# A first Fourier stage in 64-row products: two row tiles, two PSUM banks per step, and a re-ordered input queue

## The chip, the core and the metric

The kernel runs on one core of one Trainium2 chip. The core has five instruction streams: TensorE (PE in the profile, with its weight loads shown apart as PEld), VectorE (DVE), ScalarE (ACT), GpSimd (POOL) and SyncE (SP), which here only issues transfers. TensorE writes to PSUM, eight banks of 128 partitions by 512 fp32; VectorE and ScalarE copy from there to SBUF. The metric is the device time of one execution, in microseconds (us); lower is better.

## The reference, cut to what is computed

```python
def reference(x, filt_r, filt_i, moe_w_in, moe_w_out, moe2_w_in, moe2_w_out):
    X = np.fft.rfft(x, axis=1)                     # x: (2, 3008, 256) float32
    Y = X * (filt_r + 1j * filt_i)[None]           # filters: (1505, 256)
    x = np.fft.irfft(Y, n=3008, axis=1).reshape(6016, 256)
    h = x @ moe_w_in                               # (256, 2048)
    x = np.maximum(0.01 * h, h) @ moe_w_out        # (2048, 256)
    r = np.maximum(x @ moe2_w_in, 0.0)
    return (r * r) @ moe2_w_out
```

## The kernel before

The sequence of 3008 is treated as 64 x 47 (padded to 64 x 48). The transform runs in stages: a 64-point transform over the first factor (function `over_n1`, the **first stage**), a transpose (`turn`), a 96-row product with a table that holds twiddles and the second factor's transform (`spectrum`), the filter (on VectorE and GpSimd), the inverse product (`inverse`), a store to and a re-load from DRAM in another order (`store_u`, `load_v`), and the last inverse product (`sequence`). Then come the two feed-forward layers, which take the rest of the time and which the change does not touch.

There is no scheduler. Each engine's program is written out in order, and semaphores join them (`wait_ge` on one engine, `then_inc` on another).

**First stage.** `X` holds 128 rows (64 sequence positions times 2) by batch `b` (2), by `m` (24), by 256 features. A product takes `X[:, b, m, 128 features]` as the stationary operand, 128 rows by 128 columns, and streams `DM[:, 0, :]`, a 128 by 128 table of which half the entries are zero, since the two halves of the rows don't mix. Four products (four `m`) fill one PSUM bank and make a step: there are 12 chunks `c` for each feature half `half`, so 24 steps and 96 products. Each float32 product appears in the trace as two matmuls and two weight loads. ScalarE copies half 0 from banks 4 and 5 (line 501), VectorE half 1 from banks 6 and 7 (line 697). The last four steps of half 1 (`LATE`) are put between the first calls of `turn` and `spectrum`.

**The loop after it.** For 32 units `i`, TensorE runs `turn(i+3)`, `spectrum(i+2)`, `inverse(i)` (lines 874, 885, 895). ScalarE copies the transposes (`turned`, line 505) and the inverse's result (`back`, line 513). VectorE multiplies with the filter in three instructions a unit (`filtered`, lines 712, 716, 719) and GpSimd adds the two parts (line 427, the tile YF); `inverse(i)` waits for that. Between these, GpSimd also forms and splits weights of the first layer (`wi_sums`, lines 343 to 349, and `wi_split`, line 355), which wait for the transfer into the tile WIF.

**The queue.** SyncE issues, in this order: 16 pieces of `X` (line 209), two filter blocks (`FL`, line 215), tables 0 to 3 (`TB`, line 221, which wait for half of the first stage, since `TB` lies where `X` lay), a filter block, tables 4 and 5, a filter block, the first layer-one weights (`WIF`, line 224), and then in the loop what each unit needs, with the store of the unit (line 232). `load_w1i(k+1)` stands after the store of units 6, 13 and 20.

Of the kernel before, what the change touches and what calls it, by code (L numbers as in the profile page):

```python
# [5 lines left out]
B, S, D, F = 2, 3008, 256, 2048  # L6
N1, N2 = 64, 47
NJ = N1 // 2
MH = (N2 + 1) // 2
# [19 lines left out]
def fft_mlp_kernel(nc, x, filt, dft, tab, w1i, w1o, w2i, w2o, out):  # L29
    f32, f32r = mybir.dt.float32, mybir.dt.float32r  # L30
    ALU = mybir.AluOpType
    ACT = mybir.ActivationFunctionType
# [14 lines left out]
    X = at("X", [128, B, MH, D], f32, 0)  # L47
# [40 lines left out]
    with ExitStack() as ctx:  # L88
        def sem(name):
            return ctx.enter_context(nc.semaphore(name))  # L90

        PS = ctx.enter_context(nc.psum_tensor("PS", [128, 8, 512], f32))

        dft_in = sem("dft_in")
        x_in = [[sem(f"x_in{b}{g}") for g in range(len(XG))] for b in range(B)]
        n1_ps = [sem(f"n1_ps{g}") for g in range(2)]
        n1_sb = [sem("n1_sb_act"), sem("n1_sb_dve")]
        ft_in = [sem(f"ft_in{g}") for g in range(FSLOTS)]
        tb_in = [sem(f"tb_in{u}") for u in range(NJ // 2)]
# [52 lines left out]
        PAIRS = NJ // 2  # L152
        UNITS = 2 * PAIRS
        CH = B * MH // 4

        WI_UNITS, WI_STEP = 4, 7
# [5 lines left out]
        X_START = [sum(XG[:g]) for g in range(len(XG))]  # L162
        CHUNKS = 4 * KU
        W2_IN = (0, 5, 6, 7)
        LATE = 4

        def pair_cols(p):

# [36 lines left out]
        def _(sp):  # L205
# [6 lines left out]
            def load_filter(f):  # L212
                if f >= FSLOTS:
                    sp.wait_ge(prod, 3 * 2 * (f - FSLOTS + 1))
                sp.dma_start(FL[:, f % FSLOTS, :, :], filt[:, f, :, :]).then_inc(ft_in[f % FSLOTS], 16)

            def load_table(u):
                if u in (0, PAIRS - 2):
                    for half in range(2):
                        sp.wait_ge(n1_ps[half], CH // 2 if u == 0 else CH // 2 + 1)  # L220
                sp.dma_start(TB[:, u, :, :], tab[:, u, :, :]).then_inc(tb_in[u], 16)

            def load_w1i(k):
                sp.dma_start(WIF[:, k, 0:4, :], w1i[:, k, :, :]).then_inc(wi_raw[k], 16)
# [16 lines left out]

            load_x(0)
            load_x(1)
            for f in range(2):
                load_filter(f)
            for u in range(4):
                load_table(u)
            load_filter(2)
            for u in range(4, 6):
                load_table(u)  # L250
            load_filter(3)
            load_w1i(0)
            for i in range(UNITS):
                if i + 6 < PAIRS:
                    load_table(i + 6)
                if i % 2 == 0 and i // 2 + FSLOTS < PAIRS:
                    load_filter(i // 2 + FSLOTS)
                store_u(i)
                if i % WI_STEP == WI_STEP - 1 and i // WI_STEP + 1 < WI_UNITS:
                    load_w1i(i // WI_STEP + 1)  # L260
                g = (i - PAIRS - 2) // 2
                if i % 2 == 0 and 0 <= g < MH // 4:
                    load_v(0, g)
                if i in (23, 25):
# [49 lines left out]
            for p in range(NP, 2 * NP - 1):  # L314
                c, w = pair_cols(p)
# [154 lines left out]
                if j < CHUNKS:  # L470
                    w2_sums(j)

        def n1_out(c, half):

            v = TT1[half][:, c // 6, :, :].rearrange("p j n -> p (j n)").rearrange("p (q m) -> p q m", m=MH)
            return v[:, :, 4 * (c % 6):4 * (c % 6) + 4]

        XB = (2, 3)
        YB, ZB = 1, 0
# [16 lines left out]
        def _(act):  # L496
            act.dma_start(DM[:, :, :], dft).then_inc(dft_in, 16)

            for c in range(CH):
                act.wait_ge(n1_ps[0], c + 1)  # L500
                nc.scalar.activation(n1_out(c, 0), PS[:, 4 + c % 2, :].rearrange("p (m q) -> p q m", m=4), ACT.Copy).then_inc(n1_sb[0], 1)

            def turned(i):
                act.wait_ge(s2_ps, i + 1)
                nc.scalar.activation(S2[:, i % 2, :, :, :].rearrange("p b j d -> p (b j d)"), PS[0:K2, (i + 1) % 2, :], ACT.Copy).then_inc(s2_sb, 1)
# [65 lines left out]
                    act.wait_ge(xf_t, 4 * p - 1)  # L571
                    nc.scalar.activation(XH[x][:, 6, 0:w], XT[x][:, 2, 0:w], ACT.Copy).then_inc(xf_hi, 1)

            for i in range(3):
                turned(i)
            for i in range(UNITS):
                if i + 3 < UNITS:
                    turned(i + 3)
# [112 lines left out]

        @block.vector
        def _(dve):
            def n1_copy(c):

                dve.wait_ge(n1_ps[1], c + 1)
                nc.vector.tensor_copy(n1_out(c, 1), PS[:, 6 + c % 2, :].rearrange("p (m q) -> p q m", m=4)).then_inc(n1_sb[1], 1)

            def filtered(i):

# [24 lines left out]
                dve.wait_ge(y_ps, c + 1)  # L725
                nc.vector.tensor_copy(y, ps).then_inc(y_done(c)[0], 1)

            for c in range(CH - LATE):
                n1_copy(c)
            n1_copy(CH - LATE)  # L730
            for i in range(2):
                n1_copy(CH - LATE + 1 + i)
                filtered(i)
            n1_copy(CH - 1)
            for i in range(UNITS):
                if i + 2 < UNITS:
                    filtered(i + 2)
# [110 lines left out]
        def _(pe):  # L848
            pe.wait_ge(dft_in, 16)

            def over_n1(c, half):
                b, m0 = c // 6, 4 * (c % 6)
                if c >= 2:
                    pe.wait_ge(n1_sb[half], c - 1)
                for k in range(4):
                    if half == 0 and m0 + k in X_START:
                        pe.wait_ge(x_in[b][X_START.index(m0 + k)], 16)
                    mm = nc.tensor.matmul(PS[:, 4 + 2 * half + c % 2, 128 * k:128 * k + 128],
                                          X[:, b, m0 + k, half * 128:half * 128 + 128], DM[:, 0, :], start=True, stop=True)
                mm.then_inc(n1_ps[half], 1)  # L860

            for c in range(CH):
                over_n1(c, 0)
                if c < CH - LATE:
                    over_n1(c, 1)

            def turn(i):

# [45 lines left out]
                                          DM[:, 1, 0:n], start=True, stop=True)  # L914
                mm.then_inc(y_ps, 1)

            over_n1(CH - LATE, 1)
            pe.wait_ge(n1_sb[0], CH)
            turn(0)
            over_n1(CH - LATE + 1, 1)  # L920
            spectrum(0)
            turn(1)
            over_n1(CH - LATE + 2, 1)
            spectrum(1)
            turn(2)
            over_n1(CH - LATE + 3, 1)
            for i in range(UNITS):
                if i + 3 == PAIRS:
                    pe.wait_ge(n1_sb[1], CH)
                if i + 3 < UNITS:  # L930
                    turn(i + 3)
                if i + 2 < UNITS:
                    spectrum(i + 2)
                if i >= UNITS - DRAIN:
                    sequence(i - UNITS + DRAIN)
                inverse(i)
# [116 lines left out]
def dft_tables():  # L1053
    import numpy as np

    def trig(num, den):

        num = num % den
        c, s = np.cos(2 * np.pi * num / den), np.sin(2 * np.pi * num / den)
        s = np.where(2 * num % den == 0, 0.0, s)  # L1060
        c = np.where((4 * num % den == 0) & (2 * num % den != 0), 0.0, c)
        return c, s


    n1, j = np.arange(N1)[:, None], np.arange(NJ)[None, :]
    c, s = trig(n1 * j, N1)
    im = -s
    im[:, 0] = (-1.0) ** np.arange(N1)
    d = np.zeros((2, N1, NJ, 2, 2))
    for h in range(2):  # L1070
        d[h, :, :, 0, h] = c
        d[h, :, :, 1, h] = im
    d = d.reshape(128, 128)
    by_n1 = d.reshape(2, N1, 128).transpose(1, 0, 2).reshape(128, 128)
    back = d.reshape(2, N1, NJ, 2, 2).transpose(3, 4, 2, 0, 1).reshape(128, 128)
    dft = np.stack([by_n1, back, np.eye(128)], axis=1)


    tab = np.zeros((KR, NJ, TBW))
    fwd, inv = tab[:K2, :, :KR], tab[:, :, KR:]  # L1080
    n2 = np.arange(N2)
    rows = np.zeros((R, NJ), np.int64)
    for jj in range(1, NJ):
        k = jj + N1 * np.arange(N2)
        low = k <= S // 2
        sign = np.where(low, 1.0, -1.0)[:, None]
        rows[:N2, jj] = np.where(low, k, S - k)
# [82 lines left out]
```

## Time and profile before

| | |
|---|---|
| median of 3 runs | 1100.26 us (1098.84 to 1100.53) |
| the profiled execution, its own time | 1100.45 us |
| its span, first to last instruction | 1097.7 us |
| PE busy | 1083.8 us, 99% of the span |
| DVE / ACT / POOL busy | 777.1 / 566.2 / 297.2 us |

Times of the trace count from the start of the span. The profiled execution's own time is 2.75 us more than its span. A row of the timeline gives the start, the length, engine and line, what is written from what, and `xN` for N instructions merged; in brackets stands how long the engine was idle ahead of it and what ended that.

### The profile page before, as it was taken

What the parts mean: (1) busy time and instruction counts of PE and PEld (TensorE: products, weight loads), DVE (VectorE), ACT (ScalarE), POOL (GpSimd) and SP (SyncE); (2) the same over time, 40 slices, a digit from 0 to 9 for tenths busy, and PEclk for the clock granted to TensorE, in tenths of its full rate; (3) what the DMA queues carried; (4) which work ended last, traced back from release to release, by engine and by line L of the source; (5) the groups of instructions that cost most, each with busy time, mean ns of one, the idle gap of its engine ahead of it and who ended that gap; (6) DMA issues with size and microseconds to landing.
All of it is one profiled execution on the core that took longest, in us unless ns stands there. A gap on an engine that the chain in (4) does not pass through costs nothing.

```text
span 1097.7 us, 14033 instructions
## 1 busy us (share of the span) xinstructions
PE 1083.8 (99%) x5088; PEld 909.4 (83%) x5088; DVE 777.1 (71%) x1185; ACT 566.2 (52%) x981; POOL 297.2 (27%) x285
## 2 busy tenths in 40 slices
PE   8999999999999999999999999999999999999998
PEld 8778887888888888888888888888888888888887
DVE  2996889776776677677666766766776676667665
ACT  3455655555565565555454554554554454554543
POOL 0787365234234224324220120120220210220000
PEclk9999999999999999999999999999999999999999
DMA  9777500011212212112244200100100000000000
GB/s 316 209 217 258 172 1 0 21 40 43 64 44 54 48 44 58 44 44 54 60 149 159 73 1 1 39 1 1 39 1 1 37 1 1 39 1 1 39 1 36
DMA packets 69908, 66.08 MB, mean 60 GB/s; under 512 B 40784, under 2 KB 55504, under 8 KB 69840
## 3 DMA queue, kind: packets, MB, share of 16 engines
q1 hardware_dynamic: 69696, 64.99, 19.2%
q8 instruction: 40, 0.66, 0.3%
q14 instruction: 28, 0.23, 0.1%
q10 hardware_dynamic: 144, 0.20, 0.0%
HBM read 41.19 MB, written 23.99 MB: 59 GB/s over the span
## 4 chain that ended last, share of the span: by engine, by line
PE 91%; DVE 5%; DMA 2%; ACT 1%; issue 1%; SPq 1%; POOL 0%; DVEq 0%; ACTq 0%
PE PS L942 15%; PE PS L943 15%; PE PS L944 15%; PE PS L950 13%; PE PS L952 13%; PE PS L951 13%; PE PS L895 2%; PE PS L885 2%; DVE GF L806 1%; DMA X<-in_x 1%; PE PS L913 1%; DVE GL L814 1%; PE PS L874 1%; SPq L209 1%; DMA WIF<-in_w1i 1%
## 5 line engine op out<-in xcount | busy, mean ns | idle before, releaser
L637 ACT ACTIVATE GH<-GF 128x512 fp32r<-128x512 f32 (+1 forms) x384 | 238.6, 622 | 230.5 <-DVE GF L808 116.4
L814 DVE TENSOR_TENSOR GL<-GF,GH 128x512 fp32r<-128x512 f32 (+1 forms) x384 | 265.0, 697 | 106.3 <-ACT GH L637 100.0
L942 PE MATMUL PS<-GH,WOH 128*128 128x512 f32 (+1 forms) x768 | 296.6, 386 | 1.5 <-DVE GL L814 1.5
L943 PE MATMUL PS<-GL,WOH 128*128 128x512 f32 (+1 forms) x768 | 296.4, 386 | 0.0
L944 PE MATMUL PS<-GH,WOL 128*128 128x512 f32 (+1 forms) x768 | 296.1, 386 | 0.0
L950 PE MATMUL PS<-XH,WIH 128*128 128x512 f32 (+1 forms) x672 | 260.2, 387 | 1.4 <-ACT SN L615 0.7
L952 PE MATMUL PS<-XH,WIL 128*128 128x512 f32 (+1 forms) x672 | 259.2, 386 | 0.0
L782 DVE TENSOR_TENSOR GF<-PS,GF 128x512 f32<-128x512 f32 (+1 forms) x96 | 65.3, 680 | 165.9 <-ACT GF L608 165.8
L942 PEld LDWEIGHTS PS<-GH,WOH 128*128 128x128 f32 x768 | 144.2, 188 | 30.1 <-DVE GL L814 2.7
L943 PEld LDWEIGHTS PS<-GL,WOH 128*128 128x128 f32 x768 | 144.1, 188 | 27.6
L944 PEld LDWEIGHTS PS<-GH,WOL 128*128 128x128 f32 x768 | 144.1, 188 | 27.6
L950 PEld LDWEIGHTS PS<-XH,WIH 128*128 128x128 f32 x672 | 126.1, 188 | 28.2 <-ACT SN L615 1.8
L951 PE MATMUL PS<-YL,WIH 128*128 128x512 f32 (+1 forms) x384 | 148.0, 385 | 0.0
L952 PEld LDWEIGHTS PS<-XH,WIL 128*128 128x128 f32 x672 | 126.1, 188 | 24.1
L608 ACT ACTIVATE GF<-PS 128x512 f32<-128x512 f32 (+1 forms) x96 | 56.6, 589 | 167.7 <-PE PS L944 167.4
L806 DVE SCALAR_TENSOR_TENSOR GF<-GF 128x512 f32<-128x512 f32 (+1 forms) x192 | 139.1, 764 | 1.7
L808 DVE SCALAR_TENSOR_TENSOR GF<-GF 128x512 f32<-128x512 f32 (+1 forms) x192 | 121.7, 675 | 1.7
L951 PE MATMUL PS<-XL,WIH 128*128 128x512 f32 (+1 forms) x288 | 111.1, 386 | 0.0
L414 POOL TENSOR_TENSOR YL<-YT,XH 128x1024 fp32r<-128x1024 f32 (+1 forms) x22 | 52.6, 2392 | 137.5 <-DVE GL L814 137.5
L631 ACT ACTIVATE GF<-PS 128x512 f32<-128x512 f32 (+1 forms) x96 | 56.7, 591 | 57.7 <-PE PS L952 57.7
L951 PEld LDWEIGHTS PS<-YL,WIH 128*128 128x128 f32 x384 | 72.1, 188 | 13.6
L790 DVE TENSOR_TENSOR GF<-PS,GF 128x512 f32<-128x512 f32 (+1 forms) x96 | 64.5, 672 | 0.0
(70 smaller groups left out, 954.7 us busy)
## 6 DMA issues: line engine op xcount, KB each, us to landing
zu<-U SPq DMA_DIRECT2D x32, 192.0 KB, 2.9
V<-zu SPq DMA_DIRECT2D x12, 512.0 KB, 5.9
FL<-in_filt SPq DMA_DIRECT2D x16, 336.0 KB, 4.1
X<-in_x SPq DMA_DIRECT2D x8, 512.0 KB, 9.2
out_y<-YT SPq DMA_DIRECT2D x4, 1024.0 KB, 4.3
wi<-PWH SPq DMA_DIRECT2D x16, 224.0 KB, 2.5
wi<-PWL SPq DMA_DIRECT2D x16, 224.0 KB, 3.1
WIH<-wi SPq DMA_DIRECT2D x8, 448.0 KB, 3.4
```

Source lines behind the costliest of these rows:

```text
L637: nc.scalar.activation(GH[:, g, 0:width(s)], GF[:, g, 0:width(s)], ACT.Copy).then_inc(g_hi[kind], 1)
L782: nc.vector.tensor_tensor(h, PS[:, YB, 0:w], h, ALU.add).then_inc(h_sb[UA], 1)
L790: nc.vector.tensor_tensor(h, PS[:, XB[s % 2], 0:w], h, ALU.add).then_inc(h_sb[UB], 1)
L806: nc.vector.scalar_tensor_tensor(h, h, 0.01, h, ALU.mult, ALU.max).then_inc(g_sb[kind], 1)
L808: nc.vector.scalar_tensor_tensor(h, h, 0.0, h, ALU.max, ALU.mult).then_inc(g_sb[kind], 1)
L814: nc.vector.tensor_tensor(GL[:, g, 0:w], GF[:, g, 0:w], GH[:, g, 0:w].bitcast(f32), ALU.subtract).then_inc(g_lo[kind], 1)
L942: nc.tensor.matmul(acc, wh, xh, start=first, stop=False)
L943: nc.tensor.matmul(acc, wh, xl, start=False, stop=False)
L944: return nc.tensor.matmul(acc, wl, xh, start=False, stop=last)
L950: nc.tensor.matmul(acc, wh, xh, start=first, stop=False, skip_group_check=not first)
L951: nc.tensor.matmul(acc, wh, lo, start=False, stop=False, skip_group_check=not first)
L952: return nc.tensor.matmul(acc, wl, xh, start=False, stop=True, skip_group_check=not first)
```

## The change

The first stage is cut differently. A step now is eight `m` of one feature half: 12 steps in all, in an order written out in `N1_STEPS` as (chunk, half). Each `m` takes two products in place of one: rows 0 to 63 of `X` times a 64 by 64 table into one PSUM bank, rows 64 to 127 times the same table, kept a second time in rows 64 to 127, into the next bank. The host packs `x` so that the two independent row sets are the upper and the lower 64 rows. So there are 192 products of 64 rows, 128 stationary columns and 64 streamed columns, where there were 96 of 128 rows, 128 and 128. Four pairs of banks are used in turn. ScalarE copies the upper rows' bank, VectorE the lower rows' bank, 12 copies of 128 x 512 each, as before.

In the queue, `X` is followed by tables 0 and 1 and one filter block only; the rest waits until step (5, 0), the last of half 0, has been computed. `load_w1i` for blocks 1 to 3 is issued two units earlier.

```diff
-        LATE = 4
+        N1_STEPS = ((0, 0), (0, 1), (1, 0), (1, 1), (2, 0), (2, 1), (3, 0), (4, 0), (3, 1), (5, 0), (4, 1), (5, 1))
...
             def load_table(u):
-                if u in (0, PAIRS - 2):
-                    for half in range(2):
-                        sp.wait_ge(n1_ps[half], CH // 2 if u == 0 else CH // 2 + 1)
+                if u == 0:
+                    sp.wait_ge(n1_ps, N1_STEPS.index((2, 1)) + 1)
+                if u == PAIRS - 2:
+                    sp.wait_ge(n1_ps, N1_STEPS.index((3, 1)) + 1)
...
             load_x(0)
             load_x(1)
-            for f in range(2):
-                load_filter(f)
-            for u in range(4):
-                load_table(u)
+            load_table(0)
+            load_table(1)
+            load_filter(0)
+            sp.wait_ge(n1_ps, N1_STEPS.index((5, 0)) + 1)
+            load_table(2)
+            load_table(3)
+            load_filter(1)
+            load_w1i(0)
+            load_table(4)
+            load_table(5)
             load_filter(2)
-            for u in range(4, 6):
-                load_table(u)
             load_filter(3)
-            load_w1i(0)
...
-                if i % WI_STEP == WI_STEP - 1 and i // WI_STEP + 1 < WI_UNITS:
+                if i % WI_STEP == 4 and i // WI_STEP + 1 < WI_UNITS:
                     load_w1i(i // WI_STEP + 1)
...
+        def n1_bank(n, h):
+            return 2 * (n % 4) + h
+
+        def n1_out(n, h):
+            c, half = N1_STEPS[n]
+            m = 8 * (c % 3)
+            by_row = TT1[half][:, c // 3, :, :].rearrange("p j n -> p (j n)").rearrange("p (r h m) -> p r h m", h=2, m=MH)
+            return by_row[:, :, h, m:m + 8], PS[:, n1_bank(n, h), :].rearrange("p (m r) -> p r m", m=8)
...
+            for n in range(11):
+                n1_copy(n)
+            turned(0)
+            turned(1)
+            n1_copy(11)
+            turned(2)
...
+            for n in range(11):
+                n1_copy(n)
+            filtered(0)
+            n1_copy(11)
+            filtered(1)
...
-            def over_n1(c, half):
-                b, m0 = c // 6, 4 * (c % 6)
-                if c >= 2:
-                    pe.wait_ge(n1_sb[half], c - 1)
-                for k in range(4):
-                    if half == 0 and m0 + k in X_START:
-                        pe.wait_ge(x_in[b][X_START.index(m0 + k)], 16)
-                    mm = nc.tensor.matmul(PS[:, 4 + 2 * half + c % 2, 128 * k:128 * k + 128],
-                                          X[:, b, m0 + k, half * 128:half * 128 + 128], DM[:, 0, :], start=True, stop=True)
-                mm.then_inc(n1_ps[half], 1)
+            def over_n1(n, part):
+                c, half = N1_STEPS[n]
+                b = c // 3
+                if n >= 4 and part == 0:
+                    for copied in n1_sb:
+                        pe.wait_ge(copied, n - 3)
+                for k in range(4 * part, 4 * part + 4):
+                    m = 8 * (c % 3) + k
+                    if half == 0 and m in X_START:
+                        pe.wait_ge(x_in[b][X_START.index(m)], 16)
+                    for h in range(2):
+                        rows = slice(N1 * h, N1 * h + N1)
+                        mm = nc.tensor.matmul(PS[:, n1_bank(n, h), N1 * k:N1 * k + N1],
+                                              X[rows, b, m, half * 128:half * 128 + 128], DM[rows, 0, 0:N1], start=True, stop=True)
+                if part == 1:
+                    mm.then_inc(n1_ps, 1)
...
-            over_n1(CH - LATE, 1)
-            pe.wait_ge(n1_sb[0], CH)
+            for copied in n1_sb:
+                pe.wait_ge(copied, N1_STEPS.index((5, 0)) + 1)
             turn(0)
-            over_n1(CH - LATE + 1, 1)
+            over_n1(11, 0)
             spectrum(0)
             turn(1)
-            over_n1(CH - LATE + 2, 1)
+            over_n1(11, 1)
             spectrum(1)
             turn(2)
-            over_n1(CH - LATE + 3, 1)
+            for copied in n1_sb:
+                pe.wait_ge(copied, N1_STEPS.index((4, 1)) + 1)
```

TensorE's order of instructions at the program's start, before (`L858` is the first stage, `L874` the transposes, `L885` `spectrum`, `L895` `inverse`; a matmul is shown with what it writes, what it reads and the output's shape):

```order
L858 MATMUL PS<-DM,X 128x128 x84
L874 MATMUL PS<-DM,TT1A 96x128 x4
L858 MATMUL PS<-DM,X 128x128 x4
L885 MATMUL PS<-S_56,TB 112x2x128 x2
L874 MATMUL PS<-DM,TT1A 96x128 x4
L858 MATMUL PS<-DM,X 128x128 x4
L885 MATMUL PS<-S_56,TB 112x2x128 x2
L874 MATMUL PS<-DM,TT1A 96x128 x4
L858 MATMUL PS<-DM,X 128x128 x4
L874 MATMUL PS<-DM,TT1A 96x128 x4
L885 MATMUL PS<-S_56,TB 112x2x128 x2
L895 MATMUL PS<-YF,TB 96x256 x2
```

The same place after the change, where the lines are 879 (first stage), 895, 906 and 916:

```order
L879 MATMUL PS<-DM,X 128x64 x176
L895 MATMUL PS<-DM,TT1A 96x128 x4
L879 MATMUL PS<-DM,X 128x64 x8
L906 MATMUL PS<-S_56,TB 112x2x128 x2
L895 MATMUL PS<-DM,TT1A 96x128 x4
L879 MATMUL PS<-DM,X 128x64 x8
L906 MATMUL PS<-S_56,TB 112x2x128 x2
L895 MATMUL PS<-DM,TT1A 96x128 x8
L906 MATMUL PS<-S_56,TB 112x2x128 x2
L916 MATMUL PS<-YF,TB 96x256 x2
```

Ahead of the first transpose stood 84 of 96 wide products; now there stand 176 of 192 narrow ones. Between the first transposes and `spectrum` stood 4 wide ones at three places; now 8 narrow ones stand at two, and nothing at the third.

SyncE's queue at the start, before:

```order
L209 DMA X<-in_x 128x1024 x4
L215 DMA FL<-in_filt 112x768 x2
L221 DMA TB<-in_tab 112x416 x4
L215 DMA FL<-in_filt 112x768
L221 DMA TB<-in_tab 112x416 x2
L215 DMA FL<-in_filt 112x768
L224 DMA WIF<-in_w1i 128x512
```

And after:

```order
L209 DMA X<-in_x 128x1024 x4
L222 DMA TB<-in_tab 112x416 x2
L215 DMA FL<-in_filt 112x768
L222 DMA TB<-in_tab 112x416 x2
L215 DMA FL<-in_filt 112x768
L225 DMA WIF<-in_w1i 128x512
L222 DMA TB<-in_tab 112x416 x2
L215 DMA FL<-in_filt 112x768 x2
```

The two filter blocks that stood directly behind `X` with no wait have moved behind the two tables, of which the first waits; from the second pair of tables on, all wait for the end of half 0.

## Rows read from the trace of the kernel before

**Rows 1.** The page, part 1: busy time of each engine.

```profile
PE 1083.8 (99%) x5088; PEld 909.4 (83%) x5088; DVE 777.1 (71%) x1185; ACT 566.2 (52%) x981; POOL 297.2 (27%) x285
```

**Rows 2.** Windows: length, busy by engine (instructions), clock, DMA share, GB/s.

```profile
0.00:5.00 5.00, 0.17 (x1) 0.17 (x2) 0.00 (x0) 1.28 (x1) 0.21 (x4) 1.00 0.60 195
5.00:10.00 5.00, 5.00 (x33) 5.00 (x34) 0.69 (x1) 1.20 (x2) 0.00 (x0) 1.00 1.00 342
10.00:15.00 5.00, 5.00 (x47) 5.00 (x46) 2.08 (x3) 1.62 (x3) 0.00 (x0) 1.00 1.03 403
15.00:20.00 5.00, 5.00 (x47) 5.00 (x47) 2.08 (x3) 1.43 (x4) 0.00 (x0) 1.00 1.04 385
20.00:25.00 5.00, 4.54 (x41) 4.38 (x40) 0.69 (x1) 2.32 (x4) 0.00 (x0) 1.00 1.05 269
```

**Rows 3.** Timeline of PE from the start to the loop.

```profile
23.98 2.02 PE L858 MATMUL PS<-DM,X 128*128 128x128 f32 x16 [0.46 <-DMA X<-in_x]
25.84 0.60 PE L874 MATMUL PS<-DM,TT1A 128*96 128x128 f32 x4
...
36.22 0.60 PE L874 MATMUL PS<-DM,TT1A 128*96 128x128 f32 x4
...
39.11 0.60 PE L874 MATMUL PS<-DM,TT1A 128*96 128x128 f32 x4
...
41.28 0.60 PE L874 MATMUL PS<-DM,TT1A 128*96 128x128 f32 x4
```

**Rows 4.** Timeline of the weight loads (PEld) in four stretches.

```profile
4.83 3.15 PEld L858 LDWEIGHTS PS<-DM,X 128*128 128x128 f32 x15 [4.83 <-DMA DM<-in_dft]
...
7.76 14.06 PEld L858 LDWEIGHTS PS<-DM,X 128*128 128x128 f32 x125
...
103.42 6.22 PEld L913 LDWEIGHTS PS<-DM,V 128*128 128x128 f32 x55
...
109.56 1.64 PEld L913 LDWEIGHTS PS<-DM,V 128*128 128x128 f32 x14
```

**Rows 5.** Groups by form on PE in 109.72:111.1, the last of those stretches.

```profile
L913 PE MATMUL PS<-DM,V 128*128 128x64 f32 x4 | 0.7, 248 | 0.0
```

**Rows 6.** Groups by form to 130 us: two kinds of weight load, VectorE's copies.

```profile
L885 PEld LDWEIGHTS PS<-S,TB 96*112 96x112 f32 x128 | 20.4, 176 | 3.0 <-issue 0.3
L895 PEld LDWEIGHTS PS<-YF,TB 112*96 112x96 f32 x128 | 19.8, 162 | 9.0 <-POOL YF L427 3.3
L697 DVE COPY TT1B<-PS 128x512 f32<-128x512 f32 x12 | 8.3, 692 | 21.2 <-PE PS L858 21.1
```

**Rows 7.** Timeline of DVE where the loop fills.

```profile
28.36 0.69 DVE L712 TENSOR_TENSOR YF<-PS,FL 112x512 f32<-112x512 f32 x1 [0.29 <-PE PS L885]
...
33.91 0.69 DVE L697 COPY TT1B<-PS 128x512 f32<-128x512 f32 x1
34.64 0.69 DVE L712 TENSOR_TENSOR YF<-PS,FL 112x512 f32<-112x512 f32 x1
...
36.80 0.69 DVE L712 TENSOR_TENSOR YF<-PS,FL 112x512 f32<-112x512 f32 x1
```

**Rows 8.** The chain that ended last: start, length, what.

```profile
8.86 14.99 DMA X<-in_x
...
79.32 5.55 DMA WIF<-in_w1i
```

**Rows 9.** Timeline of 84:88: the stall in the loop.

```profile
84.94 0.45 POOL L343 TENSOR_TENSOR WIF<-WIF 128x128 f32<-128x128 f32 x1 [1.41 <-DMA WIF<-in_w1i]
...
87.21 1.10 PE L895 MATMUL PS<-YF,TB 112*96 112x256 f32 x4 [1.08 <-POOL YF L427]
```

**Rows 10.** Timeline of SP: issues by the queue.

```profile
17.31 2.56 SPq L221 DMA_DIRECT2D TB<-in_tab  x4
...
74.64 0.30 SPq L232 DMA_DIRECT2D zu<-U  x1
75.12 0.39 SPq L239 DMA_DIRECT2D V<-zu  x1
```

More of the change, by code:

```diff
@@ L95, in fft_mlp_kernel @@
         x_in = [[sem(f"x_in{b}{g}") for g in range(len(XG))] for b in range(B)]
-        n1_ps = [sem(f"n1_ps{g}") for g in range(2)]
+        n1_ps = sem("n1_ps")
         n1_sb = [sem("n1_sb_act"), sem("n1_sb_dve")]
@@ L471, in _ @@
                     w2_sums(j)
-        def n1_out(c, half):
-            v = TT1[half][:, c // 6, :, :].rearrange("p j n -> p (j n)").rearrange("p (q m) -> p q m", m=MH)
-            return v[:, :, 4 * (c % 6):4 * (c % 6) + 4]
+        def n1_bank(n, h):
[5 more added lines that the diff above has]
+            return by_row[:, :, h, m:m + 8], PS[:, n1_bank(n, h), :].rearrange("p (m r) -> p r m", m=8)
         XB = (2, 3)
@@ L497, in _, with n1_copy @@
             act.dma_start(DM[:, :, :], dft).then_inc(dft_in, 16)
-            for c in range(CH):
-                act.wait_ge(n1_ps[0], c + 1)
-                nc.scalar.activation(n1_out(c, 0), PS[:, 4 + c % 2, :].rearrange("p (m q) -> p q m", m=4), ACT.Copy).then_inc(n1_sb[0], 1)
+            def n1_copy(n):
+                rows, ps = n1_out(n, 0)
+                act.wait_ge(n1_ps, n + 1)
+                nc.scalar.activation(rows, ps, ACT.Copy).then_inc(n1_sb[0], 1)
             def turned(i):
@@ L572, in x_round @@
                     nc.scalar.activation(XH[x][:, 6, 0:w], XT[x][:, 2, 0:w], ACT.Copy).then_inc(xf_hi, 1)
-            for i in range(3):
-                turned(i)
+            for n in range(11):
[4 more added lines that the diff above has]
+            turned(2)
             for i in range(UNITS):
@@ L693, in _, with n1_copy @@
         def _(dve):
-            def n1_copy(c):
-                dve.wait_ge(n1_ps[1], c + 1)
-                nc.vector.tensor_copy(n1_out(c, 1), PS[:, 6 + c % 2, :].rearrange("p (m q) -> p q m", m=4)).then_inc(n1_sb[1], 1)
+            def n1_copy(n):
+                rows, ps = n1_out(n, 1)
+                dve.wait_ge(n1_ps, n + 1)
+                nc.vector.tensor_copy(rows, ps).then_inc(n1_sb[1], 1)
             def filtered(i):
@@ L726, in y_copy @@
                 nc.vector.tensor_copy(y, ps).then_inc(y_done(c)[0], 1)
[L728 to L734, printed above, removed]
+            for n in range(11):
[3 more added lines that the diff above has]
+            filtered(1)
             for i in range(UNITS):
@@ L849, in _ @@
             pe.wait_ge(dft_in, 16)
-            def over_n1(c, half):
-                b, m0 = c // 6, 4 * (c % 6)
-                if c >= 2:
-                    pe.wait_ge(n1_sb[half], c - 1)
-                for k in range(4):
-                    if half == 0 and m0 + k in X_START:
-                        pe.wait_ge(x_in[b][X_START.index(m0 + k)], 16)
-                    mm = nc.tensor.matmul(PS[:, 4 + 2 * half + c % 2, 128 * k:128 * k + 128],
-                                          X[:, b, m0 + k, half * 128:half * 128 + 128], DM[:, 0, :], start=True, stop=True)
-                mm.then_inc(n1_ps[half], 1)
[L862 to L865, printed above, removed]
+            def over_n1(n, part):
[14 more added lines that the diff above has]
+                    mm.then_inc(n1_ps, 1)
+            for n in range(11):
+                for part in range(2):
+                    over_n1(n, part)
             def turn(i):
@@ L915, in sequence @@
                 mm.then_inc(y_ps, 1)
-            over_n1(CH - LATE, 1)
-            pe.wait_ge(n1_sb[0], CH)
+            for copied in n1_sb:
+                pe.wait_ge(copied, N1_STEPS.index((5, 0)) + 1)
             turn(0)
-            over_n1(CH - LATE + 1, 1)
+            over_n1(11, 0)
             spectrum(0)
             turn(1)
-            over_n1(CH - LATE + 2, 1)
+            over_n1(11, 1)
             spectrum(1)
             turn(2)
-            over_n1(CH - LATE + 3, 1)
+            for copied in n1_sb:
+                pe.wait_ge(copied, N1_STEPS.index((4, 1)) + 1)
             for i in range(UNITS):
                 if i + 3 == PAIRS:
-                    pe.wait_ge(n1_sb[1], CH)
+                    for copied in n1_sb:
+                        pe.wait_ge(copied, len(N1_STEPS))
                 if i + 3 < UNITS:
@@ L1072, in dft_tables @@
         d[h, :, :, 1, h] = im
-    d = d.reshape(128, 128)
-    by_n1 = d.reshape(2, N1, 128).transpose(1, 0, 2).reshape(128, 128)
-    back = d.reshape(2, N1, NJ, 2, 2).transpose(3, 4, 2, 0, 1).reshape(128, 128)
+    by_n1 = np.zeros((2, N1, 128))
+    by_n1[:, :, :N1] = np.stack([c, im], axis=2).reshape(N1, N1)
+    by_n1 = by_n1.reshape(128, 128)
+    back = d.transpose(3, 4, 2, 0, 1).reshape(128, 128)
     dft = np.stack([by_n1, back, np.eye(128)], axis=1)
@@ L1138, in pack_x @@
         rows[:, :, :N2] = x.reshape(B, N1, N2, D)
-        return rows.reshape(B, 2 * N1, MH, D).transpose(1, 0, 2, 3)
+        return rows.reshape(B, N1, 2, MH, D).transpose(2, 1, 0, 3, 4).reshape(2 * N1, B, MH, D)
     def pack_in(w_in):
```

## The prediction

> **What bounds the kernel now.** I read the page first. TensorE is busy for 1083.8 of 1097.7 us [rows 1], so the time changes by what happens to TensorE's work and to its few pauses. The feed-forward layers, most of the span, are issued as before, so everything is decided ahead of them. Next the windows: from 5 to 20 us PE and PEld are both busy without a gap [rows 2], and in 20:25 PE sits idle for 0.46 us, which the timeline puts down to the last pieces of X [rows 3]. So the first stage is bound by TensorE, with the input close behind. In the loop after it, TensorE's transposes follow one another at 39.11 and 41.28, 2.17 us apart [rows 3], and VectorE's first filter product of a unit stands at 34.64 and 36.80, 2.16 us apart [rows 7]: both engines are full, and a microsecond won ahead of the loop on both reaches the end of the kernel. Two pauses remain, one where the loop fills and one at 86 us, worked out below.
>
> **What a product of the first stage costs.** This is the step on which most hangs. In the trace a float32 product is two matmuls with a weight load each. The page calls PE busy all the time, which does not say whether streaming or loading is the limit. The loads tell. A load of 112 columns is recorded with 176 ns and one of 96 columns with 162 ns, though the second has 112 rows and the first 96 [rows 6]. So 16 columns cost 14 ns, by which 128 columns occupy 112 ns, and rows don't count. In the steady stretch 125 loads take 14.06 us: (14.06 - 0.19)/124 = 0.112 us for each record [rows 4]. The loads fill that alone; streaming 128 columns may fill it too. Which one binds can be read where `sequence` ends a block with products of 64 streamed columns. With 128 columns only, 55 loads take 6.22 us, (6.22 - 0.19)/54 = 0.112. The stretch with four matmuls of 64 columns has 14 loads in 1.64 us, (1.64 - 0.19)/13 = 0.112 as well [rows 4, 5]. Had the four narrow ones taken half, it would be shorter by 4 x 0.056 = 0.22 us. So a product with 128 stationary columns costs 0.112 a record whether it streams 128 or 64 columns: the load is the bound.
>
> The change halves the streamed columns, which are not the limit, and leaves the 128 stationary columns. It doubles the records: 192 become 192 products x 2 = 384. All depends on whether the loads of the two row tiles run side by side. No row of this trace has a 64-row tile, so I bound it from both sides.
>
> - Side by side: 384/2 x 0.112 = 21.5 us, the same as 192 x 0.112 now.
> - One after the other: 384 x 0.112 = 43.0, that is +21.5 us.
> - Below nothing: only if a load of 64 rows took less than one of 128. The rows speak against it [rows 6].
>
> Two rules bear on the choice. The Trainium skill (TensorEngine Tiling, Key Properties) says that different tiles can do their loads and products in parallel; no row here shows it, and by it the stage costs 21.5 us. The Trainium skill (TensorE: Matmul & The Clock Gate, LDWEIGHTS) has the time of a load go by columns and not by contraction rows, which speaks against any gain from this change; the trace agrees (176 ns against 162).
>
> I take side by side: a load of rows 0 to 63 and one of rows 64 to 127 read different partitions, as the two engines ScalarE and VectorE do throughout, and a load already runs under a product of the same rows here (PE and PEld are both full in 5:20) [rows 2]. That is a choice, not a reading, and the other end stays as a rival with a large chance.
>
> **The sum, side by side.**
> 1. Up to the first transpose. Now it starts at 25.84 [rows 3]. After: 176 of 192 products stand ahead, 352 records. The start is slow: 15 loads from 4.83 to about 7.9 [rows 4], so 30 in pairs. The other 322 take 322 x 0.056 = 18.0, and the transpose starts at 25.9. The 0.46 pause for X is hidden now: records 305 on need the last piece, at 7.9 + 274 x 0.056 = 23.2. The last piece lands at 8.86 + 14.99 = 23.85 today [rows 8], with filters and tables mixed in: by 20 us the windows sum to 5 x (195 + 342 + 403 + 385) = 6.6 MB, while X and DM are 6.5 MB [rows 2]. Alone, X would be there at about 20; with tables 0, 1 and a filter block (0.7 MB) issued about where tables go now, at 17.31 [rows 10], by 22.6 at 269 GB/s. So +0.06.
> 2. Filling the loop. VectorE has two copies of the first stage in there, of which the second stands at 33.91 [rows 7]; the change leaves one. From its first filter product (28.36) to the third unit (34.64) is 6.28 us; without one copy of 0.72 (start to start, 33.91 to 34.64) it is 5.56. TensorE has 24 records x 0.112 = 2.7 us of the first stage in there, and then 32 x 0.056 = 1.8, so it isn't late. TensorE waits for this chain now: transposes stand at 36.22 and 39.11, 2.89 apart where 2.17 would do [rows 3]. Against the 0.7 won, `spectrum(2)` loses its cover and waits some 0.2 for ScalarE's copy of the third transpose (about as long as VectorE's copy, 0.69 [rows 6]). I take -0.5, bounds 0 and -0.7. GpSimd's waits move with VectorE.
> 3. The stall at 86. TensorE idles 1.08 us for YF, which GpSimd adds after two sums of weights, of which the first waited 1.41 for WIF [rows 9]. That transfer was issued at 79.32 and took 5.55 us [rows 8]. The change issues it behind the store of unit 18, at 74.64, and ahead of the first re-load V at 75.12 [rows 10]. It lands at about 81 at the worst, 3.9 us ahead of its use at 84.94. So -1.08. The V blocks land about half a microsecond later; the first `sequence` stands ahead of `inverse(29)`, eleven units of 2.17 us on, so nothing waits.
> 4. At nothing: the 12 copies each of ScalarE and VectorE, 0.69 us on VectorE as now [rows 6], lie under steps of 1.79 us with four pairs of banks. If the pairs ran twice as fast they would still fit under 0.9. Tables 2 to 5, the filters and the first WIF now wait for step (5, 0), at 24.1: the 956 KB up to WIF take about 3.6 us at 269 GB/s [rows 2] and land by 30 with some 2 us of start; they are wanted for VectorE's third unit, near 34.6 [rows 7], and for the sums that GpSimd does after it. Without that cover each microsecond of delay is one on the path. Four changes between 64-row and 128-row products where the loop fills may each cost a drain; nothing shows one. The bounds are 0 and 0.25, the mean length of a narrow matmul [rows 5], for each: up to +1.0.
>
> Sum: 1100.45 + 0.06 - 0.5 - 1.08 = **1098.9**, against the profiled execution's own 1100.45, which is 0.2 above the median. With drains up to +1.0 and the fill between its bounds, this case has 1098 to 1101.
>
> **The rivals.**
> - *Loads one after the other.* Decides if the load path is one for the whole array. Then the first transpose comes at 7.9 + 337 x 0.112 = 45.5, +19.7; the fill has 32 x 0.112 = 3.6 for 2.7, +0.9, less the 0.5; the stall goes, -1.08. That is 1100.45 + 19.7 + 0.4 - 1.08 = 1119.5. For it: in the trace a load never stands beside another. Against it: the rows differ. It ends on the other side.
> - *Half overlapped.* The products come tile by tile, in the order load, matmul, load, matmul of the upper rows, then the same of the lower. If a tile's first load is free to run beside the other's and its second is not, a pair of records takes 0.112 + 0.056, 0.084 each: the first transpose comes at 7.9 + 332 x 0.084 = 35.8, +10; with -1.5 and a little more in the fill, 1109.
> - *Half-height loads are quicker.* If 64 rows load in half the time, the pairs run at 0.028 a record, and TensorE waits for X. With X there at 20 to 21 and 48 records to go (1.4 us), the first transpose is at about 22.2, -3.6; with -0.5 and -1.08, 1095.3. The two load rows speak against it [rows 6].
> - *The issue is the limit.* If TensorE can't start a record each 0.056, the pairs run slower than their loads would let them. At 0.06 a record the 322 records take 19.3 in place of 18.0 and the time is 1100.2; the rows show nothing closer than 0.112 on average [rows 4]. This is the upper side of my own case and has a tenth of the whole, out of the 0.44. The Trainium skill (TensorE: Matmul & The Clock Gate, the part on the 56 ns gap) gives about 62 ns a matmul for the sequencer in one of its settings; no run here shows it, and by it the time would be an estimated 1100.9.
>
> **How the numbers follow.** Side by side 0.44, one after the other 0.30, half overlapped 0.14, quicker loads 0.12. The likeliest gives 1098.9, by 0.12% below the own time. A measurement can tell about 0.2% here, 2.2 us. Faster by that: the last case, 0.12, and a third of mine, if X, the fill and the stall all give their most: 0.27. Same: 0.27. Slower: 0.46, the two rivals and a rest of mine. The range has to reach both outer cases: 1094.8 to 1121. My own case alone: 1097 to 1101.
>
> **What would show it.** Right: about 17 or 18 weight loads a microsecond in 8:25 (now 9), the first transpose near 25.9, no idle of PE near 86. Wrong in the main step: 9 loads a microsecond and a first transpose near 45, or 12 and 36; or TensorE pausing for X all through the stage, with the transpose at 22. The fill is wrong if VectorE's third unit starts more than 5.8 us after its first; the stall, if GpSimd still waits for WIF at line 343.

## The result, and the profile after

The changed kernel takes 1120.7 us (median of 4 runs, 1120.11 to 1121.28), the kernel before 1099.55 in the same comparison. The ratio is 1.0193, 95% interval 1.0176 to 1.0211: slower by 21 us. I had forecast 1098.9.

The page of the changed kernel, parts 1 and 2, answers to [rows 1]:

```profile
PE 1105.4 (99%) x5280; PEld 930.6 (83%) x5280; DVE 776.8 (69%) x1185; ACT 566.3 (51%) x981; POOL 297.3 (27%) x285
PEclk9999999999999999999999999999999999999999
```

TensorE is busy for 21.6 us more, VectorE and ScalarE are unchanged. The timeline of PE from the start answers to [rows 3]; lines 879, 895, 906 and 916 are the first stage, the transposes, `spectrum` and `inverse`:

```profile
4.55 2.83 PE L879 MATMUL PS<-DM,X 64*128 64x64 f32 x24 [4.55 <-DMA DM<-in_dft]
8.54 35.25 PE L879 MATMUL PS<-DM,X 64*128 64x64 f32 x328 [1.16 <-DMA X<-in_x]
43.72 1.09 PE L895 MATMUL PS<-DM,TT1A 128*96 128x128 f32 x4
44.73 1.97 PE L879 MATMUL PS<-DM,X 64*128 64x64 f32 x16
46.64 2.05 PE L906 MATMUL PS<-S,TB 96*112 96x256 f32 x4
...
53.21 1.73 PE L895 MATMUL PS<-DM,TT1A 128*96 128x128 f32 x8
54.95 1.12 PE L906 MATMUL PS<-S,TB 96*112 96x256 f32 x4
55.91 1.03 PE L916 MATMUL PS<-YF,TB 112*96 112x256 f32 x4
56.77 0.60 PE L895 MATMUL PS<-DM,TT1A 128*96 128x128 f32 x4
```

The first transpose comes at 43.72 where it came at 25.84. In the long stretch a record costs (35.25 - 0.42)/327 = 0.107 us. That number alone looks like the rival with the loads one after the other, and so does the time (1119.5 by that rival). The same rows say otherwise. Four transposes, whole-array instructions that the change did not touch, take 1.09 us at 43.72 and 0.60 at 56.77 and before [rows 3]. `spectrum` takes 2.05 at 46.64, and 1.12 at 54.95. Everything on TensorE runs at half speed until about 54.6 us, and at full speed from there. In the trace's list of clock events the first one, to the full 2.4 GHz, stands at 54.6 us; in the trace of before it stands at 7.8. The PEclk line of the page shows 9 from the first slice in both: it can't show the level ahead of the first event. Nor can the windows, which answer to [rows 2] with both queues full and a clock of 1.00 in the middle of the slow stretch:

```profile
20.00:25.00 5.00, 5.00 (x50) 5.00 (x50) 1.33 (x2) 1.14 (x2) 0.00 (x0) 1.00 0.02 10
```

The timeline has one pause as well: TensorE waited 1.16 us for a piece of X behind its first 24 records. Whether that pause held the clock down is a rival below.

The groups of weight loads by form to 130 us, of which the last is `sequence`, at the full level:

```profile
L879 PEld LDWEIGHTS PS<-DM,X 64*128 64x128 f32 x384 | 41.3, 329 | 6.6 <-DMA DM<-in_dft 4.5 <-DMA X<-in_x 1.4 <-ACT TT1B L513 0.4
...
L934 PEld LDWEIGHTS PS<-DM,V 128*128 128x128 f32 x82 | 9.8, 192 | 0.3
```

A load of 128 columns is recorded with 329 ns here, and its records start 0.107 apart: three are under way at a time. Whole-array loads at the full level are recorded with 192 ns and start 0.112 apart [rows 4], so fewer than two are. In the list of single instructions the loads of the changed kernel start in pairs 7 ns apart, and the pairs 213 ns apart. So the two row tiles do load side by side; `e2_narrow` below has the comparison at the same level.

### The profile page after: what moved, and what is told of

It reads as the page before. It is cut to its first block, busy times and chain, and to the rows that moved or that the text cites. A ratio compares the mean times of both kernels' runs of the same rounds, so it can differ in the third digit from the quotient of the medians.

```text
span 1118.4 us, 14415 instructions
## 1 busy us (share of the span) xinstructions
PE 1105.4 (99%) x5280; PEld 930.6 (83%) x5280; DVE 776.8 (69%) x1185; ACT 566.3 (51%) x981; POOL 297.3 (27%) x285
## 4 chain that ended last, share of the span: by engine, by line
PE 94%; DVE 4%; ACT 1%; DMA 1%; issue 0%; SPq 0%; DVEq 0%; ACTq 0%
PE PS L965 15%; PE PS L966 15%; PE PS L967 15%; PE PS L973 13%; PE PS L975 13%; PE PS L974 13%; PE PS L879 3%; PE PS L906 3%; PE PS L916 2%; DVE GF L821 1%; PE PS L895 1%; PE PS L934 1%; DVE GL L829 1%; DMA X<-in_x 1%; ACT GH L653 0%
## 5 line engine op out<-in xcount | busy, mean ns | idle before, releaser
L974 PE MATMUL PS<-XL,WIH 128*128 128x512 f32 (+1 forms) x288 | 111.1, 386 | 0.0
```

The lines of the kernel that those rows point to most:

```text
L974: nc.tensor.matmul(acc, wh, lo, start=False, stop=False, skip_group_check=not first)
```

## The experiments

The theory: the tiles run side by side as forecast, and the loss is the clock, which stays at 1.2 GHz because each load has only 64 columns streamed under it. Rivals: (1) loads one after the other; (2) the 64-row form as such holds the clock down; (3) the new queue and order, or the pause of 1.16 us for X, does.

**Streaming 128 columns (`e1_wide`).** Loads, copies, queue and order stay as in the change.

```diff
+                        wide = 2 * N1 if k < 7 else N1
-                        mm = nc.tensor.matmul(PS[:, n1_bank(n, h), N1 * k:N1 * k + N1],
-                                              X[rows, b, m, half * 128:half * 128 + 128], DM[rows, 0, 0:N1], start=True, stop=True)
+                        mm = nc.tensor.matmul(PS[:, n1_bank(n, h), N1 * k:N1 * k + wide],
+                                              X[rows, b, m, half * 128:half * 128 + 128], DM[rows, 0, 0:wide], start=True, stop=True)
```

> The changed kernel, but each 64-row product streams 128 columns of the table (64 real, 64 zero ones that the next product overwrites), except the last of a bank. Same instructions, same loads, twice the streamed columns. Clock theory (the two row tiles do run side by side, but TensorE stays at the lower of its two clock levels while the array streams only half of the time): the clock rises within the first few us, a record costs 0.056, the first transpose is at 25.5 to 26.5 us and the time is 1098 to 1100.5 us. Rival, loads one after the other at 0.107 to 0.112 us: nothing changes, first transpose near 44, time 1120 to 1122. Rival, the 64-row form itself holds the clock down: streaming still fits under the load, so the time stays at 1120 to 1122.

Measured: 1098.77 us against 1099.34, ratio 0.9994 (0.9983 to 1.0004), 22 us below the changed kernel. Its timeline of PE:

```profile
4.55 22.07 PE L880 MATMUL PS<-DM,X 64*128 64x128 f32 x352 [4.55 <-DMA DM<-in_dft]
26.55 0.64 PE L896 MATMUL PS<-DM,TT1A 128*96 128x128 f32 x4
...
39.48 0.60 PE L896 MATMUL PS<-DM,TT1A 128*96 128x128 f32 x4
```

The clock event is at 9.2 us. Rivals 1 and 2 fall: the 352 records ahead of the first transpose, with the same loads in the same 64-row form, take 22.07 us in place of 39.2. So does the queue as a cause, since it is that of the change. More work streamed, 22 us less. This execution had no pause for X, so the pause remains as a rival until the next run.

**Narrow products on the whole array (`e2_narrow`).** The kernel before, streaming half of the table; half of the first stage's output is left out. VectorE first fills the four banks with zeros (not shown), which is done before the table lands.

```diff
-                    mm = nc.tensor.matmul(PS[:, 4 + 2 * half + c % 2, 128 * k:128 * k + 128],
-                                          X[:, b, m0 + k, half * 128:half * 128 + 128], DM[:, 0, :], start=True, stop=True)
+                    mm = nc.tensor.matmul(PS[:, 4 + 2 * half + c % 2, 128 * k:128 * k + 64],
+                                          X[:, b, m0 + k, half * 128:half * 128 + 128], DM[:, 0, 0:64], start=True, stop=True)
```

> The kernel before, with whole-array products (128 rows), but each streams only the first 64 columns of the table; the other half of the first stage's output is left out (it stays at a fill of zeros). Clock theory: with the array streaming half of the time the clock stays at its lower level, a record costs 0.213, 168 records ahead of the first transpose take 36 us, it comes at 40 to 42 us and the time is 1113 to 1119 us. Rivals (loads one after the other, or the 64-row form as cause): nothing of either is in this kernel, a record costs 0.112 by its load, the time is 1098 to 1101.

Measured, one run: 1120.66 us. Its timeline of PE:

```profile
4.65 36.10 PE L861 MATMUL PS<-DM,X 128*128 128x64 f32 x168 [4.65 <-DMA DM<-in_dft]
40.54 1.06 PE L877 MATMUL PS<-DM,TT1A 128*96 128x128 f32 x4
```

A record costs (36.10 - 0.42)/167 = 0.214, the clock event is at 55.1 us. No row tile is in this kernel, nor the new queue or a pause for X, and streaming 64 columns in place of 128 costs it the same 21 us: rival 3 falls too. The weight loads in the window 10:40, at the lower level in both, first of the changed kernel and then of this one:

```profile
L879 PEld LDWEIGHTS PS<-DM,X 64*128 64x128 f32 x284 | 30.4, 330 | 0.0
```

```profile
L861 PEld LDWEIGHTS PS<-DM,X 128*128 128x128 f32 x142 | 30.4, 333 | 0.0
```

Twice as many loads of 64 rows in the same time: side by side. The first transpose is where I expected it; the time is 1.7 us over my range, since I had not counted that the loop also fills at half speed (19.21 us from the first transpose to that of the seventh unit, 40.54 to 59.75, against 13.27 before).

**Dense products ahead (`e7_warm`).** Five products of 384 columns before the first step.

```diff
+            for r in range(5):
+                nc.tensor.matmul(PS[:, 7, 0:384], DM[:, 2, :], DM[:, :, :].rearrange("p a b -> p (a b)"), start=True, stop=True)
```

> The changed kernel with five dense products of 384 streamed columns ahead of the first stage (results unused), some 4.3 to 5 us of extra work. It asks whether the higher clock, once granted, holds through narrow products. If it holds: records at 0.056 from about 10 us on, first transpose near 29 to 30, time 1102 to 1105 us. If the clock falls back in the stage: 1122 to 1126. Rival, loads one after the other: 1125, with records at 0.107 whichever level.

Measured, one run: 1102.62 us. Its timeline of PE:

```profile
4.57 5.37 PE L885 MATMUL PS<-DM 128*128 128x384 f32 x10 [4.57 <-DMA DM<-in_dft]
9.87 19.87 PE L879 MATMUL PS<-DM,X 64*128 64x64 f32 x352
```

The event is at 8.4 us, inside the dense products, and the first transpose at 29.67, both as expected of a clock that holds. Then the narrow records of the change cost (19.87 - 0.28)/351 = 0.0558 us, and the level holds for all of them. The 5.3 us of extra work bring back 18 us.

**Only the first two steps wide (`e10_wide_start`).** The edit of `e1_wide` with `if k < 7 and n < 2`.

> The changed kernel; only the first two of the twelve steps stream 128 columns a product, the other ten 64 as in the change. If the clock, once granted, holds through narrow products (as in the run with five dense products ahead): the event comes at 8 to 11 us, records at 0.056 after it, first transpose at 25.5 to 27, time 1098 to 1100. If it needs wide products all along: it falls back within the stage, 1110 to 1121.

Measured: 1098.98 us against 1099.29, ratio 0.9999 (0.9989 to 1.0009). Its timeline of PE:

```profile
4.50 21.46 PE L880 MATMUL PS<-DM,X 64*128 64x128 f32 x352 [4.50 <-DMA DM<-in_dft]
25.89 0.64 PE L896 MATMUL PS<-DM,TT1A 128*96 128x128 f32 x4
26.46 1.11 PE L880 MATMUL PS<-DM,X 64*128 64x64 f32 x16
27.49 1.12 PE L907 MATMUL PS<-S,TB 96*112 96x256 f32 x4
...
32.26 1.12 PE L907 MATMUL PS<-S,TB 96*112 96x256 f32 x4 [0.25 <-ACT S L517]
```

The event is at 7.9, the first transpose at 25.89. Ten of twelve steps are those of the change, so narrow products keep the clock but don't raise it here.

**96 columns (`e12_three_quarters`).** `wide = N1 + 32 if k < 7 else N1`.

> The changed kernel with 96 streamed columns in place of 64 in seven of eight products. Clock theory: between the 64 columns that kept the lower level for 50 us and the 128 that raised it at 9 us nothing was measured; either it rises early (time 1098 to 1101) or late (1110 to 1121). A record costs the same at either level as with 64 columns, 0.107 or 0.056.

Measured, one run: 1119.93 us, event at 55.9:

```profile
4.78 37.81 PE L880 MATMUL PS<-DM,X 64*128 64x96 f32 x352 [4.78 <-DMA DM<-in_dft]
42.52 1.09 PE L896 MATMUL PS<-DM,TT1A 128*96 128x128 f32 x4
```

With 96 columns the clock stays down as with 64. The record costs 0.107 as before: the load sets it.

**Tile order (`e6_tile_order`, `e11_tile_order_wide_start`).** The loops over `h` and `k` are exchanged, so four products of one tile follow one another; the second kernel adds the wide start.

```diff
-                for k in range(4 * part, 4 * part + 4):
...
-                    for h in range(2):
+                for h in range(2):
+                    for k in range(4 * part, 4 * part + 4):
```

> The changed kernel, but within a half step the four products of the upper rows come first and then the four of the lower rows, so that the next instruction is nearly always of the same row tile. Clock theory with tiles side by side only when they alternate: records at up to 0.213 each, first transpose at 70 to 80 us, time 1150 to 1160. If TensorE pulls loads of the other tile ahead by several products: no change, 1120.7. Rival, loads one after the other anyway: no change, 1120.7.

> The same wide start, but four products of the upper rows and then four of the lower in each half step. The run with this order at the lower level had 352 records in 41.24 us, 0.117 each, against 0.107 with the alternating order. If that is a cost in cycles, at the higher level a record costs 0.061 and the time is 1 to 2 us above the run with the alternating order. If the order matters only for what the clock sees, the times are equal.

Measured, one run each: 1124.32 and 1102.33 us. Their timelines of PE, the first stage:

```profile
4.79 41.24 PE L879 MATMUL PS<-DM,X 64*128 64x64 f32 x352 [4.79 <-DMA DM<-in_dft]
```

```profile
4.65 25.16 PE L880 MATMUL PS<-DM,X 64*128 64x128 f32 x352 [4.65 <-DMA DM<-in_dft]
```

Against the changed kernel the first transpose comes 2.2 us later (45.95 for 43.72), but the changed kernel had lost 1.16 us to its pause for X. Against `e12_three_quarters`, which had no pause, the order costs 41.24 - 37.81 = 3.4 us over 352 records at the lower level; with a wide start it costs 3.7 us (25.16 against the 21.46 of `e10_wide_start`). I had expected a jump to 1150 or nothing for `e6_tile_order`. It is neither: if one tile's loads had to follow one another, a record would cost the 0.214 of `e2_narrow`, and it costs (41.24 - 0.42)/351 = 0.116. So with products of one tile in a row, loads of the other are still started early, though not all.

For `e11_tile_order_wide_start` I had expected 1 to 2 us above `e10_wide_start`, and the single runs are 3.4 apart. By the starts of single instructions 1.5 of the 3.7 us fall in the first 64 records, where the clock rose at 9.2 us and not at 7.9; after them sixteen records take 1.00 us for 0.89, and at the lower level 1.83 for 1.71. The extra is about the same in time at both levels; a cost in TensorE's cycles would halve. What sets it, these runs don't settle. The clock event of `e6_tile_order` is the latest of all, at 59.5 us.

**The queue parts (`e3_w1i`, `e5_both`) on the kernel before.**

```diff
-                if i % WI_STEP == WI_STEP - 1 and i // WI_STEP + 1 < WI_UNITS:
+                if i % WI_STEP == 4 and i // WI_STEP + 1 < WI_UNITS:
```

`e5_both` adds the new order of the first loads, with `sp.wait_ge(n1_ps[0], CH)` behind the first filter block.

> The kernel before with one part of the change alone: load_w1i for blocks 1 to 3 two units earlier. If the stall at 86 us is worth what the trace shows: no idle of TensorE near 86, -1.08 us, ratio about 0.9990. Rival, the stall only moves to the next late transfer: ratio 1.0000 with another pause of about 1 us in 84 to 100.

> The kernel before with both queue parts of the change (X with nothing behind it but tables 0 and 1 and one filter, the rest behind the end of half 0; load_w1i earlier), products unchanged. If X alone lands sooner: the last piece lands near 21.3 as in the changed kernel, the pause of 0.46 us at 23.98 is gone, together -1.5 us, ratio about 0.9986. Rival, the later tables and filters now hold up the filling of the loop: the gain of X is given back, ratio 0.9990.

The rows on X's pieces, first in `e3_w1i`, then in `e5_both` (issue to landing):

```profile
DMA to landing us min/median/max: 3.6/8.7/12.6
```

```profile
DMA to landing us min/median/max: 3.6/8.6/12.9
```

Measured: `e3_w1i` 1098.97 us, ratio 0.9994 (0.9985 to 1.0003); `e5_both` 1098.25, ratio 0.9989 (0.9980 to 0.9998), both against 1099.41. The interval of `e3_w1i` includes 1, so what its part is worth is read from the trace alone. TensorE has no pause between 84 and 104 us in either. From the seventh unit's transpose to the first matmul of layer one it is 78.96 us in the trace of before and 77.83 in `e3_w1i`: 1.13 for the stall. The other part I can't confirm. The last piece of X lands 12.9 us after its issue in `e5_both` and 12.6 in `e3_w1i`, which has the old order, against 15.0 in the kernel before [rows 8]: the late X of [rows 3] was that execution's. The medians differ by 0.7 us, inside the intervals.

**Early warm-up (`e8_after_warm`, `e9_before_warm`).** VectorE fills a tile at the start, and TensorE streams it while it waits for the table: three products on the changed kernel, two on `e5_both`.

```diff
+            pe.wait_ge(filled, 1)
+            for r in range(3):
+                nc.tensor.matmul(PS[:, 7, :], SN[:, 0:128], SN[:, :], start=True, stop=True)
             pe.wait_ge(dft_in, 16)
```

> The changed kernel with three dense products on a tile filled by VectorE, ahead of the wait for the table and X (results unused), so that TensorE has been streaming densely when the narrow products begin. Clock theory: the higher level is granted before or soon after they begin and holds; records at 0.056 from about 5.5, first transpose near 25.5, time 1097 to 1098.5 us, some 22 us below the changed kernel. If three products are too few to raise it: 1121 to 1122. Rival, loads one after the other: 1121 to 1122 as well, but with the clock event early.

> Both queue parts and whole-array products as in the kernel before, plus two dense products on a filled tile ahead of the wait for the table. Clock theory: the slow stretch of 3 us at the start, worth 1.5 us, falls into the wait for the transfer; first transpose near 24, ratio to before 0.9970 to 0.9980, unless X holds the stage back (its last piece lands near 21.3), then 0.9980 to 0.9986. Rival: the start is bound by the arrival of X and not by the clock, ratio as e5_both.

Measured: `e8_after_warm` 1098.71 us, ratio 0.9992 (0.9983 to 1.0001); `e9_before_warm` 1097.25, ratio 0.9978 (0.9969 to 0.9987), the fastest of all and clear of the kernel before. Timelines of PE, first `e8_after_warm`, then `e9_before_warm`:

```profile
1.46 4.60 PE L868 MATMUL PS<-SN 128*128 128x512 f32 x6 [1.46 <-DVE SN L746]
5.98 19.87 PE L884 MATMUL PS<-DM,X 64*128 64x64 f32 x352
25.78 0.64 PE L900 MATMUL PS<-DM,TT1A 128*96 128x128 f32 x4
```

```profile
1.46 3.78 PE L856 MATMUL PS<-SN 128*128 128x512 f32 x4 [1.46 <-DVE SN L732]
5.03 2.46 PE L866 MATMUL PS<-DM,X 128*128 128x128 f32 x20
8.01 1.60 PE L866 MATMUL PS<-DM,X 128*128 128x128 f32 x12 [0.52 <-DMA X<-in_x]
9.83 15.48 PE L866 MATMUL PS<-DM,X 128*128 128x128 f32 x136 [0.21 <-DMA X<-in_x]
25.14 0.60 PE L882 MATMUL PS<-DM,TT1A 128*96 128x128 f32 x4
```

The clock events are at 5.0 and 5.2 us. The time of `e8_after_warm` is 22 us below the changed kernel, as expected, and 0.2 over my range. The ratio of `e9_before_warm` is in its range, but the first transpose is at 25.14 and not near 24: TensorE now waits for X twice, 0.73 in all, and its profiled execution (1097.59) is no faster than that of `e5_both` (1097.52), whose clock happened to rise at 7.9. The events of the kernels with a dense start and no warm-up lie at 7.8 (before), 7.9, 7.9, 9.2, 9.2 and 10.5 us; in the two traces with a warm-up during the wait it comes before the first product or just behind it. The times spread less too, 1096.68 to 1097.59 in `e9_before_warm` against 1097.35 to 1099.71 in `e5_both`, 11 runs each. That the earlier event is where the 1.0 us between their medians comes from is argued, not shown.

## Why the prediction was wrong, point by point

- **The bound of a product.** Right. The load sets the price: a narrow record costs 0.107 us at the lower level with 64 columns and with 96, and 0.0558 in pairs at the higher. The halved streaming brought nothing.
- **Side by side.** Right, and a choice when I made it. With the clock up, 352 records took 19.87 us, 0.0558 each against the 0.056 of the sum. The Trainium skill (TensorEngine Tiling, Key Properties) has different tiles load in parallel; here the runs agree.
- **Sum, item 1: the step that failed.** It says "The start is slow: 15 loads from 4.83 to about 7.9 [rows 4], so 30 in pairs. The other 322 take 322 x 0.056 = 18.0". I took the slow start for a stretch of time that ends at 7.9 whatever TensorE does. It ends when the clock rises, and the narrow products did not raise it for 50 us. They ran at 0.107, and the first transpose came at 43.72, not 25.9. In `e10_wide_start`, whose clock rose at 7.9, it came at 25.89. A small part is not the clock: 1.16 us of the delay are the pause for X early in the stage, which the sum does not have. `e12_three_quarters`, without it, has its first transpose at 42.52.
- **Item 2, the fill.** From the first transpose to the one of the seventh unit it was 13.27 us before (25.84 to 39.11). With the clock up it is 12.93 in `e1_wide` (26.55 to 39.48): -0.34, where I took -0.5; in `e10_wide_start` it is 12.88, -0.39. There VectorE's third unit starts 5.55 us after its first (28.73 and 34.28), the 5.56 of the sum, and the third `spectrum` waits 0.25 us for ScalarE's copy of the third transpose, where I took some 0.2. In the changed kernel it is 17.39 (43.72 to 61.11), +4.12, since most of it ran at the lower level. Each switch between 64-row and 128-row products costs something: in `e10_wide_start` the half step behind the first transpose starts 0.57 later and not the 0.44 that transposes take elsewhere, and `spectrum` starts 1.03 behind that, where 16 records at 0.056 are 0.90. That is 0.13 each way, within my bounds; the second time it is 0.53 and 1.04 (single instructions).
- **Item 3, the stall.** Right: -1.13 for -1.08.
- **X.** The last piece landed 12.1 us after its issue in the changed kernel, by 21, within my bound; but as shown it also does so in the old order.
- **The rivals.** The serial one gave 1119.5, near the 1120.7 measured, by a mechanism that is not there. Its sign came as well, 9 loads a microsecond in 8:25 (156 in 17 us; 308 in `e10_wide_start`), so what I had named as proof could not tell it from half speed. The clock, which decides it, was no rival of mine at all. The evidence was in front of me: 15 loads in 3.15 us, 0.21 each, and then 0.112 each [rows 4], a start at half speed whose end I did not ask a cause for.
- **The whole.** 17.88 us later at the first transpose, 4.12 more in the fill, 1.32 less between there and layer one (of which 1.1 is the stall): 20.7, the difference of the spans (1118.4 and 1097.7). With the clock up, the sum fits the trace: the span of `e10_wide_start` is 1.5 us below that of before. That the medians of such kernels (1098.77, 1098.98) lie on my 1098.9 is partly luck: I started from an execution of 1100.45, and the median of before in those comparisons was 1099.3, so the gain between medians is 0.3 to 0.6 us, and both intervals of the ratio include 1. Two slips in the working change nothing: 7.9 + 337 x 0.112 is 45.6, and 1098.9 is 0.14% below the profiled execution's own time, not 0.12%.

## What to carry to other kernels

When a product is made smaller, ask what TensorE's clock sees as well as what the product costs: at the start of a kernel, thinner streaming can leave the whole engine at half speed, and padding the stream with zeros then saves time, 22 us here. Read the level from instructions that the change did not touch, not from a clock line that starts with its first event. And a number that fits a theory is no proof of it: one look at another kind of instruction in the same trace told 0.107 at 1.2 GHz apart from 0.107 of loads in a row.

## What the runs showed of the hardware

- Two 64-row tiles load and stream side by side: 0.0558 us a record of 128 stationary columns in pairs, against 0.112 on the whole array; no gain over whole-array products here, since the number of records doubles. At the lower level 284 of their loads took the 30.4 us of 142 on the whole array.
- TensorE's clock rose at 7.8 to 10.5 us where the first stage streamed 128 columns under each load of 128; where it streamed 96, or 64 in row tiles, or 64 on the whole array, it rose at 54.6 to 59.5, behind transposes of 128 columns and products of 256. Streaming densely in the first two steps alone was enough (7.9 and 9.2), and so were dense products ahead of the stage (5.0, 5.2 and 8.4). Once up, it held through 20 us of the same 64-column products. The Trainium skill (TensorE: Matmul & The Clock Gate, Part 1, What's actually happening) says that the clock follows how busy TensorE has been. The trace agrees only if "busy" is not the profile's: in 20:25 of the changed kernel PE is busy for 5.00 of 5.00 us, at 1.2 GHz.
- With four products of one tile in a row, some of the other tile's loads still start early. Sixteen records take 1.83 us for 1.71 at the lower level and 1.00 for 0.89 at the higher.
- A change between 64-row and 128-row products cost 0.09 to 0.14 us at the higher level (`e10_wide_start`: 0.57 and 0.53 for 0.44, 1.03 and 1.04 for 0.90).
